# Sums of second weights moved to the end of GpSimd's period, their rounding and split to the second half of the next

**Trace summary.** How to read it: one execution, slowest core, us unless ns; L and a number is a source line. 1 busy time by engine, 2 the same in 40 slices (tenths; PEclk the granted TensorE clock), 3 DMA queues, 4 the chain that set the end, 5 groups by cost and what they waited for, 6 DMA issues and landing times.

```text
span 1787.2 us, 29436 instructions
## 1 busy us (share of the span) xinstructions
PE 1758.1 (98%) x10544; PEld 1623.4 (91%) x10544; DVE 1262.1 (71%) x1974; ACT 759.6 (43%) x1274; POOL 564.2 (32%) x411
## 2 busy tenths in 40 slices
PE   8999999889999999999999999999999999999999
PEld 4677888688899999998999999999999999999998
DVE  9877777578766666665666666666777666676668
ACT  8878788433444444443223223223332232232322
POOL 0232346679899999993020000000000000000000
PEclk9999999999999999999999999999999999999999
DMA  7776663577788888886987877777778777777764
GB/s 238 211 183 165 162 168 78 218 272 280 284 304 308 304 302 304 303 315 229 333 273 255 271 253 255 267 256 261 258 256 305 256 249 271 255 265 256 255 217 177
DMA packets 192430, 450.05 MB, mean 252 GB/s; under 512 B 25888, under 2 KB 98096, under 8 KB 167728
## 3 DMA queue, kind: packets, MB, share of 16 engines
q1 hardware_dynamic: 192160, 448.29, 74.7%
q10 hardware_dynamic: 144, 0.09, 0.0%
HBM read 315.46 MB, written 132.85 MB: 251 GB/s over the span
## 4 chain that ended last, share of the span: by engine, by line
PE 89%; DVE 3%; POOL 3%; issue 1%; DMA 1%; ACT 0%; POOLq 0%; DVEq 0%
PE banks L1137 9%; PE banks L1139 9%; PE banks L1138 9%; PE banks L1159 9%; PE banks L1161 9%; PE banks L1160 9%; PE banks L892 5%; PE banks L1012 4%; PE banks L1011 4%; PE banks L1010 4%; PE banks L976 4%; PE banks L980 4%; PE banks L978 4%; PE banks L858 4%; PE banks L837 2%; PE banks L838 2%
## 5 line engine op out<-in xcount | busy, mean ns | idle before, releaser
L1137 PE MATMUL banks<-x_hi,w 128*128 128x384 f32 x896 | 299.6, 334 | 2.1 <-DMA w<-w_parts 2.1
L1159 PE MATMUL banks<-high,w 128*128 128x384 f32 x896 | 299.4, 334 | 0.4 <-DVE t_sum_r L1935 0.4
L1139 PE MATMUL banks<-x_hi,w 128*128 128x384 f32 x896 | 299.3, 334 | 0.0
L1161 PE MATMUL banks<-high,w 128*128 128x384 f32 x896 | 299.3, 334 | 0.0
L2083 POOL TENSOR_TENSOR w<-stage,w 128x1024 fp32r<-128x1024 f32 (+1 forms) x96 | 246.2, 2570 | 43.9 <-ACT w L1318 43.3
L1138 PE MATMUL banks<-x_r,w 128*128 128x384 f32 x704 | 235.2, 334 | 0.0
L1137 PEld LDWEIGHTS banks<-x_hi,w 128*128 128x128 f32 x896 | 168.2, 188 | 3.2 <-DMA w<-w_parts 3.1
L1159 PEld LDWEIGHTS banks<-high,w 128*128 128x128 f32 x896 | 168.1, 188 | 0.7 <-issue 0.7
L1161 PEld LDWEIGHTS banks<-high,w 128*128 128x128 f32 x896 | 168.2, 188 | 0.0
L1139 PEld LDWEIGHTS banks<-x_hi,w 128*128 128x128 f32 x896 | 168.1, 188 | 0.0
L976 PE MATMUL banks<-x_hi,w 128*128 128x384 f32 x448 | 153.0, 341 | 15.2 <-DVE col_sum L1729 5.7
(11 more groups left out here) (193 smaller groups left out, 3727.4 us busy)
## 6 DMA issues: line engine op xcount, KB each, us to landing
w<-w_parts SPq DMA_DIRECT2D x448, 256.0 KB, 4.1
w<-w_parts SPq DMA_DIRECT2D x112, 1024.0 KB, 5.9
w_parts<-w SPq DMA_DIRECT2D x32, 1792.0 KB, 7.5
stage<-in_expert_w SPq DMA_DIRECT2D x32, 1024.0 KB, 4.8
w_parts<-w SPq DMA_DIRECT2D x96, 256.0 KB, 4.4
raw<-in_qk SPq DMA_DIRECT2D x32, 576.0 KB, 6.6
w_parts<-w_sums_hi SPq DMA_DIRECT2D x32, 512.0 KB, 3.1
w_parts<-w_sums_r SPq DMA_DIRECT2D x32, 512.0 KB, 4.1
```

The costliest lines, as they stand in the source:

```text
L1137: pe.matmul(dst, hi[:, f], high[:, i, :], start=fresh and i == 0, stop=False, skip_group_check=True)
L1139: mm = pe.matmul(dst, lo[:, f], high[:, i, :], start=False, stop=i == 1, skip_group_check=True)
L1159: pe.matmul(dst, hi, high, start=fp == 0, stop=False)
L1161: mm = pe.matmul(dst, lo, high, start=False, stop=fp == FPAIRS - 1)
```

**Timings so far.**

| | before |
|---|---|
| median of three runs | 1787.34 us (1787.08 to 1789.99) |
| profiled execution, its own time | 1789.04 us |
| its span | 1787.2 us |
| TensorE busy | 98% of the span |
| VectorE busy | 71% |
| ScalarE busy | 43% |
| GpSimd busy | 32% of the span; 350.9 of the 380 us from 400 to 780 us |
| TensorE busy from 400 to 780 us | 375.6 of 380 us |
| TensorE granted clock | 0.997 of full speed |

**Task.**

```python
x = attention(q, k, v, bias).reshape(2304, 512)
P = exp(x @ w_gate - max)
for _ in range(8):
    P /= P.sum(1, keepdims=True) + 1e-09
    P /= P.sum(0, keepdims=True) + 1e-09
    P *= N / E
for e in range(8):
    h = np.maximum(x @ w1[e], 0.0)       # 512 x 1024
    out += P[:, e:e+1] * (h @ w2[e])     # 1024 x 512
```

**Change tried.** Three engines and SyncE get a new order of the same work. GpSimd: `sum_second(g + 1)` goes behind the splits of the first weights of `g + 2`. ScalarE: `round_sums(g)` goes from the end of period `g - 1` to the middle of period `g`. VectorE: `split_second(g)` goes from the second half of period `g - 1` to the second half of period `g`. SyncE: `store_sums(g)` goes behind the other stores of the same turn.

```diff
@@ SyncE
                         load_weights(g + 2)
...
-                if g > 0:
-                    store_sums(g)
                 sp.wait_ge(w_split, NW * (g + 1))
                 if g == 0:
                     store_first(0)
...
                 if g + 1 < PERIODS:
                     sp.wait_ge(w_split, NW * (g + 1) + 2)
                     store_first(g + 1)
+                if g > 0:
+                    store_sums(g)
@@ ScalarE
                     keep_first(g)
-                if g == 1:
-                    round_sums(1)
...
                 round_hidden(g, 1)
+                if g > 0:
+                    round_sums(g)
                 if g < 2:
                     round_weights(g + 1, 2)
                 round_hidden(g, 2)
...
                     round_weights(g + 2, 0)
-                if 0 < g and not change:
-                    round_sums(g + 1)
                 if 0 < g < PERIODS - 2:
                     round_weights(g + 2, 1)
@@ VectorE
                     first_combine(g)
-                if g == 1:
-                    split_second(1)
...
                 add_tile(g - 1, 0)
+                if g > 0:
+                    split_second(g)
                 split_hidden(g, 2)
...
                     add_tile(g - 1, j)
-                    if j == 3 and 0 < g and not change:
-                        split_second(g + 1)
@@ GpSimd
                 if g + 2 < PERIODS:
                     sum_weights(g + 2)
                 if g + 1 < PERIODS:
                     split_weights(g + 1, 2)
-                sum_second(g + 1)
                 if 0 < g < PERIODS - 2:
                     for i in range(2):
                         split_weights(g + 2, i)
+                sum_second(g + 1)
```

**After the run.** Run time went up by 5.1%.

| | time, us (median) | against the kernel before, 95% interval |
|---|---|---|
| before | 1787.65 (5 runs) | |
| after | 1879.0 (1878.11 to 1880.56) | 1.0511 (1.0496 to 1.0525) |

The change makes the kernel 91.4 us slower. The loss arises in the first pair: TensorE's first product of the second pair starts at 928.70 us after the change and at 839.25 us before, which is 89.5 of the 90.0 us between the two profiled spans.

The account below looks back on a forecast made before the run. GpSimd's loop of 19.5 us was to exceed TensorE's period of about 15.4 us; 28 x 4.0 = 112 us, less 11, makes 101, lowered to about 98, giving 1885 us, between 1860 and 1905.

Parts of the forecast that it names:

- nothing covers the load any more: GpSimd after the change: it next sums the block being loaded, so the load's 4.8 us landing lies open.
- 14.5 us of work and 5.0 us of flight make a turn of 19.5 us: GpSimd's loop: 14.5 us work plus about 5.0 us to issue and land the load, 4.0 to 4.1 over TensorE's period.
- 28 exposed turns of 4.0 us, less 11 us of slack, about 98 us in all: Stage with 32 periods: loads exposed in about 28, 112 us less 11 makes 101, lowered to about 98 us.
- The slack: Between the end of GpSimd's sums and ScalarE's keep of the first product: some 11 us, gone after three periods.
- about 1782 us as the time with a covered load: Load not tied to the sums each turn, GpSimd's idle before the splits gone; faster by over 0.2%: 3%.

**Why the prediction was right, and where it was incomplete.**

**The main cause.** The kernel after takes 1879.0 us against 1787.65 because two transfers are tied to the sums of second weights, and moving the sums and their stores to the end of their lines leaves both uncovered. A turn of GpSimd grows to 19.35 us on average (the sums of turn 4 and turn 30 begin at 395.91 and 899.03 us), where it took 15.92 before; GpSimd waited 170.0 us for loads in 29 turns. With half of each load freed from the sums and the stores of the sums put ahead of the others, but all computing engines in the changed order, the kernel took 1781.83 us.

**The step "nothing covers the load any more".** It holds: the wait is 6.48 us in the turn shown. Loading half of the weights early, with everything else as changed, brings the time to 1809.13 us.

**The step "14.5 us of work and 5.0 us of flight make a turn of 19.5 us".** This sum is the length of one turn of GpSimd. The sum was right (19.35 us measured), its terms were not. The flight cost about 6.4 us, because SyncE now issues its stores 0.04 us behind the load; with the sums' stores put ahead of the others again the load lands in 4.9 us instead of 6.2. The work fell to 13.2 us: a 1024-wide split took 2.87 us on average before (500 to 780 us) and 2.38 us after. The two errors cancelled, which was luck.

The fall of the split fits the Trainium skill, "SBUF — State Buffer", section "SBUF: two separate sides". It says that a VectorE instruction with two SBUF inputs and a GpSimd instruction that reads SBUF take turns on a shared pair of ports, each for its whole length. The traces agree: before, VectorE's split of the sums began at 588.39 us for 2.08 us, and GpSimd's split beside it took 3.34 us where others took 2.39 us; after, VectorE's split began at 613.61 us, while GpSimd stood idle, and took 1.23 us. No run here isolates this overlap.

**The step "28 exposed turns of 4.0 us, less 11 us of slack, about 98 us in all".** The total was 91.4 us, and the number of turns was right: TensorE waited for ScalarE's copy of the first product in 28. The two sizes were off. A turn grew by 3.4 us on average and not by 4.0, because the early turns before the change were longer than the 15.26 us read (15.92 on average). The slack was to last three turns, but TensorE's product at 370.51 us already waited 2.05 us for ScalarE's copy, right behind the first load whose whole flight lay open (GpSimd waited 6.39 us for it, until 365.99 us). ScalarE's keeps of the first product of period 2 and of period 31, after, enclose the stage:

```profile
351.71 0.49 ACT L1334 ACTIVATE p_copy<-banks 128x384 f32<-128x384 f32 x1 [1.06 <-PE banks L980]
...
910.39 0.49 ACT L1334 ACTIVATE p_copy<-banks 128x384 f32<-128x384 f32 x1 [6.15 <-PE banks L980]
```

Before, they stood at 361.61 and 825.01 us. So the stage between them grew by 95.3 us (558.7 against 463.4), the change gained 9.9 us ahead of it, and it lost 4.6 us more behind it, most of it in one gap of 3.90 us in front of TensorE's first product of the second pair (none stood there before): 95.3 - 9.9 + 4.6 = 90.0, the difference of the two spans. What released that product is not shown.

**What the prediction left out.** Two things, of opposite sign.

First, the stores. It treated them as harmless, but GpSimd's next sums wait until the stores of the last sums have landed. These now go out behind all other stores and land after 10.7 us (high parts) instead of 3.1. Putting back GpSimd's order alone, which by the prediction should have undone the loss, gave only 1868.47 us. That the prediction came out all the same is in part luck: in this change the loop through the stores is almost as long as the one through the load, and not longer. Had the load alone been covered, the prediction would have missed, by some 20 us as with half of it loaded early (1809.13 us), or by some 80 us as here.

Second, a gain. The 9.9 us gained ahead of the stage come from period 1, where TensorE stood idle before the change. It waited 2.65 us (until 341.23 us) for a copy that ScalarE made only behind the rounding of the first sums, and later longer. The chain of waits of the kernel before, 350 to 366 us:

```profile
355.52 0.73 POOL w_sums L2108
...
356.28 1.07 ACT w_sums_hi L1406
...
357.37 1.73 DVE w_sums_r L1791
359.10 0.08 DVE top L1711
359.18 0.14 issue
359.31 0.66 PE banks L976
```

VectorE waited for the sums before it kept the largest logit, for which TensorE's next product waited 5.48 us. In the new order this stall is gone (TensorE is busy for 15.0 of 15 us from 350 to 365 us). The keep of period 2, at 361.61 us before and at 351.71 us after, stood between 351.4 and 351.7 us in all four experiments too. These include the one with SyncE's order put back and the one with GpSimd's, so neither of these two is needed for the gain, which points to the new order of ScalarE and VectorE; no run puts back these two. The kernel with both transfers freed is 6.7 us faster than the one before. In its profiled execution, whose span is 9.5 us shorter than before, 10.1 us are gained up to the keep of period 2 and 6.3 us from there to the keep of period 31, and about 7 us are lost behind it.

The prediction had named about 1782 us as the time with a covered load, if GpSimd's idle in front of the splits vanished. The number agrees with the 1781.83 us, the reason is not shown: the gain up to period 2 lies in TensorE's stall.

**What to carry to other kernels.**

When work moves to the end of an engine's line, list everything that waits for its last reader: a load that reuses its input, a store of its output, and the next turn that waits for that store. Each of these transfers needs other work beside it, or it becomes part of the period. Tie a load only to those readers that read the bytes it overwrites; splitting a load by its readers was worth 64 to 70 us here. In a shared queue, put the transfer that someone waits for ahead of those that nobody waits for; that was worth 27 to 33 us.

**What the runs showed of the hardware.**

A transfer took longer with transfers issued close behind it: the same 1 MB load landed in 4.9 us (median) with 2.0 us of quiet behind its issue, where the sums' stores went ahead of the others, and in 6.2 us with stores 0.04 us behind it, in the kernel after and in the one with GpSimd's order put back. It also took longer behind others: behind the load and the other stores, the 512 KB store of the sums' high parts landed in 10.7 us; ahead of them, before the change, in 3.1 us.

TensorE's granted clock fell with its idle gaps. Before the change, from 350 to 359 us TensorE was busy for 3.83 us of 9, and in the next stretch, 359 to 364 us, the granted clock was 0.53, that is near the lower level, 1.2 GHz; the rows of the chain at that place show its matmuls starting every 0.32 us, and every 0.17 us from 364 us on. So the stall in period 1 cost more than its own 5.48 us: thirteen products took 4.50 us, and at 0.17 us each they would have taken about 2.2 us (an estimate). In the kernel after, the clock was 0.94 from 400 to 860 us, with TensorE busy for 401.0 of 460 us.
